# First of two routed feed-forward stages: a down projection that streams weights and router columns over token blocks

### What does this kernel compute?

```python
def _attn_ref(q, k, v, agents):
    a2k = sm(agents, k)            # softmax(scale * agents @ k^T)
    agent_v = a2k @ v
    q2a = sm(q, agents)
    return (q2a @ agent_v).astype(np.float32)

def _moe2_ref(x, w_gate, w1, w2):  # _moe_ref: logits = xn @ en.T / tau, the rest alike
    logits = x @ w_gate
    expert_idx = np.argmax(logits, axis=1)
    logits_shift = logits - logits.max(-1, keepdims=True)
    probs = np.exp(logits_shift)
    probs /= probs.sum(-1, keepdims=True) + 1e-09
    gate_w = probs[np.arange(N), expert_idx]
    for e in range(E):
        mask = expert_idx == e
        xe = x[mask]
        h = np.maximum(xe @ w1[e], 0.0)
        ye = h @ w2[e]
        out[mask] = gate_w[mask, None] * ye
    return out

def reference(**kwargs):
    x = _attn_ref(...).reshape(B * S, D)
    x = _moe_ref(x=x, ...)         # first stage, m = 0
    return _moe2_ref(x=x, ...)     # second stage, m = 1
```

### Which lines change?

Stage 1's `down` now has the form of stage 2's. Its second weights get 8 more columns per chunk, W2 times the router's weights, so that each matmul streams 136 columns and the sum of a token block holds the result and its router logits. `post` is gone; `yT` holds rows of tokens, and VectorE and ScalarE read the logits and the result from it. The extra columns are computed during the pass over V, once for each expert: eight fp32 transposes, two ScalarE copies, eight small fp32 matmuls and two VectorE operations; for that, the router's weights are divided by their largest absolute value, which goes back in as the scale of the softmax's exponential. The pass over V is written in line in place of a loop, the transposed tokens move from PSUM bank 5 to 6, and `ag`, `emb` and `e_sq` lie in other buffers.

```diff
+DW = (D + E, D)
+W_2 = tuple(FCH * dw for dw in DW)
+def attention_steps_in_line(emit):
+    for b in range(B):
+        for q in range(QUADS):
+            i, j = divmod(q - PEEL, 4)
+            emit(Unit(b * QUADS + q), (b, j, i) if 0 <= i < STEADY else None)
...
+        y_sums = ps[:, 4:6, 0:2 * DW[0]].rearrange("p b (c k) -> p b c k", k=DW[0])
+        y_rows = yT.rearrange("p (c k) -> p c k", k=DW[0])
...  GpSimd
+            pool.wait_ge(g_max, 1)
+            pool.partition_all_reduce(wgm[:, 1:2], wgm[:, 0:1], P, bass.bass_isa.ReduceOp.max).then_inc(g_all, 1)
...
+                    if w:
+                        wait_apart(pool, (g_tps, e + 1))
                     w_load(pool, 0, w, e + 1)
...  ScalarE, pass over V
+                if trip is not None and trip[1] == 0:
+                    act.wait_ge(g_tps, trip[2] + (trip[0] * STEADY + 2))
+                    for k in range(2):
+                        last = act.activation(kT[:, k, :], ps[:, k, :], ACT.Copy)
+                    last.then_inc(g_tsb, 1)
...  ScalarE, stage 1
-                    act.activation(yT, ps[:, 4, :], ACT.Copy).then_inc(f.ysb, 1)
+                    act.activation(yT.rearrange("p (b n) -> p b n", b=2), ps[:, 4:6, 0:2 * DW[0]], ACT.Copy).then_inc(f.ysb, 1)
...
-                        square(1, lambda c: ps[:, 6, c * D:(c + 1) * D], 4, 18, s + 1)
+                        square(1, lambda c: y_rows[:, c, 0:D], 4, 18, s + 1, f.ysb)
...  VectorE, pass over V
+            def gate_columns(e):
+                sums = ps[:, 2, 0:FCH * E].rearrange("p (c e) -> p c e", e=E)
+                high, low = (w_second(e * W_E[0], part)[:, :, D:D + E] for part in range(2))
+                dve.wait_ge(g_ps, e + 1)
+                dve.wait_ge(FF[0].wsc[1], e + 1)
+                ch(TS(high, sums, wsc[:, 5:6], None, ALU.mult))
+                ch.wait()
+                STT(low, sums, wsc[:, 5:6], high, ALU.mult, ALU.subtract).then_inc(g_done, 1)
...  VectorE, stage 1
-                    raw = ps[:, 7, 0:4 * E].rearrange("p (c e) -> p c e", e=E)
+                    raw = y_rows[:, :, D:D + E]
...
-                    dve.wait_ge(r.x, s + 1)
+                    dve.wait_ge(f.ysb, s + 1)
...  TensorE, pass over V
+                if trip is not None and trip[1] == 0:
+                    e = trip[2] + trip[0] * STEADY
+                    pe.wait_ge(FF[0].wld[1], e * 16 + 16)
+                    if e:
+                        pe.wait_ge(g_done, e)
+                    for c in range(FCH):
+                        last = tr(ps[:, c // 4, c % 4 * P:(c % 4 + 1) * P], w_staged(0, 1, e)[:, c, :], ident[:, :])
+                    last.then_inc(g_tps, 1)
+                if trip is not None and trip[1] == 2:
+                    e = trip[2] + trip[0] * STEADY
+                    pe.wait_ge(g_unit, 1)
+                    pe.wait_ge(g_tsb, e + 1)
+                    for c in range(FCH):
+                        last = mm(ps[:, 2, c * E:(c + 1) * E], kT[:, c // 4, c % 4 * P:(c % 4 + 1) * P], wg[:, :],
+                                  start=True, stop=True)
+                    last.then_inc(g_ps, 1)
...  TensorE, stage 1 (post and the old down of m == 0 are taken out)
+                def down(s, ew, c):
+                    dw = DW[m]
+                    wh = W[:, bass.ds(ew + (W_M[m] + 2 * F + c * dw), dw)]
+                    wl = W[:, bass.ds(ew + (W_M[m] + 2 * F + W_2[m] + c * dw), dw)]
                     if c == 0:
-                        pe.wait_ge(r.rows, s + 1)
+                        pe.wait_ge(*((f.ysb, s) if m == 0 else (r.rows, s + 1)))
                     pe.wait_ge(f.hlo, s * FCH + (c + 1))
                     for t in range(4):
-                        out, at = ps[:, 4, t * D:(t + 1) * D], slice(t * P, (t + 1) * P)
-                        mm(out, hh[c][:, at], wh, start=c == 0 and t == 0, stop=False, skip_group_check=True)
+                        out, at = (y_sums[:, t // 2, t % 2, :] if m == 0 else ps[:, 4, t * D:(t + 1) * D]), slice(t * P, (t + 1) * P)
+                        first = c == 0 and t % (2 if m == 0 else 4) == 0
+                        mm(out, hh[c][:, at], wh, start=first, stop=False, skip_group_check=True)
                         mm(out, hh[c][:, at], wl, start=False, stop=False, skip_group_check=True)
                         last = mm(out, hl[c][:, at], wh, start=False, stop=c == FCH - 1, skip_group_check=True)
...  body: order of a group, now one for both stages
-                    post(s)
-                    if m == 0:
-                        down(s + 1, ew, 0)
                     x_transposes(s + 1, 1 - j, s * 8 + (16 if j == 0 else 24))
-                    if m == 0:
-                        down(s + 1, ew, 1)
                     for c in range(4, FCH):
-                        if m == 1 and c == 4:
+                        if c == 4:
                             pe.wait_ge(f.hlo, (s + 1) * FCH + 1)
                         up(s, j, ew, c)
-                        if m == 1 and c == 4:
+                        if c == 4:
                             down(s + 1, ew, 0)
                             down(s + 1, ew, 1)
                         down(s + 1, ew, c - 2)
...
                         if c == 6 and m == 0:
+                            pe.wait_ge(r.pos, s + 1)
                             ranks(1, 7, s + 1, 4)
```

More of the change, by code:

```diff
@@ L33 @@
 FCH = F // P
-W_E, W_M = 4 * F, 4 * F * E
+DW = (D + E, D)
+W_2 = tuple(FCH * dw for dw in DW)
+W_E = tuple(2 * F + 2 * w2 for w2 in W_2)
+W_M = (0, E * W_E[0])
 SCALE = 1.0 / float(D) ** 0.5
@@ L122, in agent_attention_and_two_routed_ffns @@
         sorted_d = [nc.dram_tensor(f"sorted{m}", [DUMP + G, ROW], fp32, kind="Internal").ap() for m in range(2)]
-        W = sb("W", [P, 2 * W_M], fp16)
+        W = sb("W", [P, W_M[1] + E * W_E[1]], fp16)
         wst = sb("wst", [P, 2 * F])
@@ L133, in agent_attention_and_two_routed_ffns @@
         prob = sb("prob", [P, 2, 4 * A])
+        ag = diff[0:A, :, :].rearrange("a s n -> a (s n)")[:, 0:B * D].rearrange("a (b d) -> a b d", d=D)
+        emb, e_sq = prob[0:E, 0, 0:D], prob[0:E, 1, 0:D]
         ident = sb("ident", [P, P])
@@ L162, in agent_attention_and_two_routed_ffns @@
         wsc = sb("wsc", [P, 10])
+        wgm = sb("wgm", [P, 4])
         wsc2 = sb("wsc2", [P, 2])
@@ L185, in agent_attention_and_two_routed_ffns @@
         hl = [carve(G, fp16) for _ in range(FCH)]
-        yT = carve(G)
+        yT = carve(4 * DW[0])
         sq = carve(4 * D)
@@ L205, in agent_attention_and_two_routed_ffns @@
         s_small = sem("s_small")
+        g_max = sem("g_max"); g_all = sem("g_all"); g_unit = sem("g_unit")
+        g_tps = sem("g_tps"); g_tsb = sem("g_tsb"); g_ps = sem("g_ps"); g_done = sem("g_done")
         s_dchain = sem("s_dchain")
@@ L307, in w_stage, with w_staged @@
             return wst[:, e % 2 * F:(e % 2 + 1) * F] if isinstance(e, int) else wst[:, bass.ds((e % 2) * F, F)]
+        def w_staged(m, w, e):
+            t = w_stage(m, w, e)
+            return t if w == 0 else t.rearrange("p (c d) -> p c d", d=D)
         def w_load(eng, m, w, e):
@@ L321, in next_part @@
             h = F if half is None else F // 2
-            return W[:, bass.ds(i * (2 * F) + (W_M + part * F + (half or 0) * h), h)]
+            return W[:, bass.ds(i * (2 * F) + (W_M[1] + part * F + (half or 0) * h), h)]
         def next_load(eng, w, e):
@@ L329, in w_part, with w_second @@
         def w_part(m, w, part, eoff):
-            return W[:, bass.ds(eoff + (m * W_M + w * 2 * F + part * F), F)]
+            if w == 0:
+                return W[:, bass.ds(eoff + part * F, F)]
+            return w_second(eoff, part)[:, :, 0:D]
+        def w_second(eoff, part):
+            return W[:, bass.ds(eoff + (2 * F + part * W_2[0]), W_2[0])].rearrange("p (c k) -> p c k", k=DW[0])
         def s_cols(u):
@@ L481, in _ @@
             pool.nop().then_inc(s_const, 1)
+            pool.wait_ge(g_max, 1)
+            pool.partition_all_reduce(wgm[:, 1:2], wgm[:, 0:1], P, bass.bass_isa.ReduceOp.max).then_inc(g_all, 1)
+            pool.sem_inc(g_tps, 1)
             def w_reduce(m, w, e):
@@ L499, in _ @@
             pool.wait_ge(FF[0].wlo[1], E)
+            pool.wait_ge(g_tps, E + 1)
             next_load(pool, 0, 0)
@@ L611, in v_step, with square @@
                                scale=SCALE).then_inc(v_prob, 1)
+                if trip is not None and trip[1] == 0:
[3 more added lines that the diff above has]
+                    last.then_inc(g_tsb, 1)
                 if trip is not None and trip[1] == 1:
                     w_high(0, 1, trip[2] + trip[0] * STEADY)
-            attention_steps(act, v_step, 0)
-            def square(r, src, nt, sums, done):
-                act.wait_ge(RT[r].x, done)
+            attention_steps_in_line(v_step)
+            def square(r, src, nt, sums, done, ready):
+                act.wait_ge(ready, done)
                 for c in range(nt):
@@ L625, in exps @@
```

(68 more changed lines are left out.)

12 lines of the change are left out of this document (3 added, 9 removed).

### What did one profiled run look like?

The page is one execution under the profiler, slowest core; times in us unless marked ns, Lnnn a source line. Parts: engine busy times, 40 slices in busy tenths (PEclk is TensorE's granted clock), DMA queues, the critical chain, the costliest instruction groups (busy, mean ns, idle before and its releaser), DMA issues.

```text
span 1591.5 us, 43322 instructions
## 1 busy us (share of the span) xinstructions
PE 1422.9 (89%) x11180; PEld 978.6 (61%) x11181; DVE 1090.4 (69%) x4722; ACT 918.0 (58%) x2577; POOL 585.9 (37%) x653
## 2 busy tenths in 40 slices
PE   5877688789579999999999999959999999999995
PEld 4766577678435555555555555437777777777774
DVE  2665489999958888888888777645555555565553
ACT  2643277677536666667666666625555555555553
POOL 2001157777723333433333332222333333333332
PEclk7888888886689999999999999969999999999998
DMA  4558633333122221222221111121111111111111
GB/s 127 175 167 225 196 94 101 106 97 90 53 94 60 61 67 53 73 59 68 61 55 40 49 44 40 41 84 48 46 48 51 45 47 44 47 47 49 50 47 31
DMA packets 76380, 118.59 MB, mean 75 GB/s; under 512 B 13999, under 2 KB 37785, under 8 KB 76329
## 3 DMA queue, kind: packets, MB, share of 16 engines
q1 hardware_dynamic: 52649, 63.22, 15.2%
q0 software_dynamic: 22528, 52.65, 10.6%
q10 hardware_dynamic: 1152, 2.13, 0.4%
HBM read 77.59 MB, written 41.54 MB: 75 GB/s over the span
## 4 chain that ended last, share of the span: by engine, by line
PE 65%; DVE 19%; issue 8%; DMA 3%; ACT 2%; POOL 1%; DVEq 1%; SPq 0%; ACTq 0%; POOLq 0%
PE ps L1419 9%; PE ps L1421 9%; PE ps L1420 9%; PE ps L1430 5%; PE ps L1431 5%; PE ps L1432 5%; PE ps L1445 4%; PE ps L1447 4%; PE ps L1446 4%; PE ps L1397 3%; PE ps L1286 3%; PE ps L1411 2%; DMA wst<-in_moe_w 2%; DVE arena L1197 1%; PE ps L1408 1%
## 5 line engine op out<-in xcount | busy, mean ns | idle before, releaser
L1197 DVE SCALAR_TENSOR_TENSOR arena<-ps,arena 128x512 f16<-128x512 f32 x736 | 493.3, 686 | 233.8 <-ACT arena L705 221.5
L705 ACT ACTIVATE arena<-ps 128x512 f16<-128x512 f32 x736 | 434.3, 603 | 361.5 <-PE ps L1421 356.0
L514 POOL DMA_INDIRECT sorted<-arena,posi x368 | 360.1, 979 | 451.3 <-DVE posi L973 327.6
L514 POOL DMA_INDIRECT out<-arena,posi x188 | 183.0, 973 | 349.5 <-DVE posi L1178 296.8
L1419 PE MATMUL ps<-arena,W 128*128 128x512 f16 x736 | 281.0, 382 | 8.3 <-issue 4.2
L1421 PE MATMUL ps<-arena,W 128*128 128x512 f16 x736 | 280.9, 382 | 0.0
L1420 PE MATMUL ps<-arena,W 128*128 128x512 f16 x736 | 280.9, 382 | 0.0
L1430 PE MATMUL ps<-W,arena 128*128 x1472 | 260.8, 219 | 4.1 <-ACT arena L694 2.1
L1432 PE MATMUL ps<-W,arena 128*128 x1472 | 260.8, 219 | 0.0
L1431 PE MATMUL ps<-W,arena 128*128 x1472 | 260.7, 219 | 0.0
L1430 PEld LDWEIGHTS ps<-W,arena 128*128 128x128 f16 x1472 | 144.0, 98 | 37.0 <-issue 4.8
(11 more groups left out here) (213 smaller groups left out, 2273.2 us busy)
## 6 DMA issues: line engine op xcount, KB each, us to landing
arena<-sorted SPq DMA_DIRECT2D x96, 260.0 KB, 2.6
wst<-in_moe_w POOLq DMA_DIRECT2D x32, 512.0 KB, 4.8
kring<-in_k SPq DMA_DIRECT2D x44, 256.0 KB, 3.0
vring<-in_v SPq DMA_DIRECT2D x44, 256.0 KB, 3.6
kring<-in_q SPq DMA_DIRECT2D x44, 256.0 KB
sorted<-arena,posi POOLq DMA_INDIRECT x368
out<-arena,posi POOLq DMA_INDIRECT x188, 2.2
sorted<-padrow SPq DMA_DIRECT2D x9, 260.0 KB, 3.7
```

What stands on the lines that cost most here:

```text
L514: pool.indirect_dma_start(target, bass.IndirectOffsetOnAxis(ap=posi[0:n, slot, c:c + 1], axis=0), rows[slot][0:n, c, 0:width], None, bound ...
L705: act.activation(hh[c], ps[:, c % 4, :], ACT.Relu).then_inc(f.hhi, 1)
L1197: STT(hl[c], ps[:, c % 4, :], 0.0, hh[c], ALU.max, ALU.subtract).then_inc(f.hlo, 1)
```

### How fast was the old version?

| | |
|---|---|
| time, median of 3 | 1594.28 us |
| the profiled execution | 1593.15 us, span 1591.5 us |
| TensorE matmul busy | 1422.9 us (89%) |
| TensorE weight load busy | 978.6 us (61%) |
| VectorE busy | 1090.4 us (69%) |
| ScalarE busy | 918.0 us (58%) |
| GpSimd busy | 585.9 us (37%) |
| chain that ended last | TensorE 65%, VectorE 19%, issue 8%, DMA 3% |

### What happened to the run time?

The kernel now needs 0.98% less time.

The kernel after takes 1576.97 us (median of 4, 1576.33 to 1582.7) against 1593.68 us for the kernel before (median of 4): 16.7 us or 1.0% less, ratio 0.9902 (95% interval 0.9878 to 0.9927). The profiled execution is the slowest of the four, 1582.7 us with a span of 1581.0 us, so the differences of its parts sum to 10.5 us and not to 16.7.

What follows compares the result with a forecast made beforehand. The prediction took TensorE to limit both feed-forward stages, with VectorE stopping the gain in stage 1's first 32 groups. It summed 1594 - 25 (stage 1) + 6 (pass over V) = 1575 us and forecast 1574 us, range 1554 to 1593.

Steps and rivals of the forecast that it cites:

- TensorE's work in a group: Stage 1 after the change: 11.04 us as in stage 2, plus 0.32 for added columns and 0.1 for ranks, about 11.5 us.
- VectorE stops the gain in the first 32 groups: Stage 1: VectorE's work of 12.2 us (conversions) and 11.4 us (maximum) a group holds these groups at 12.1 us.
- the allowance for coupling: Stage 1, first 32 groups: coupling included, 12.1 us a group is expected in place of VectorE's mean of 11.8 us.
- The groups' starting point: Stage 1 before the change: 12.5 us a group over all 46, giving gains of 32 x 0.4 + 14 x 0.9 = 25 us.
- The pass over V: Router columns add about 3 us an expert on TensorE, 24 us in all; much falls into idle time, so 6 us charged.
- strongest way to the other side: Stage 1's first 32 groups stay at 12.5 us, the last 14 give 8, V's pass takes 15 more: 1601 us; slower 0.13.
- The sum: Whole kernel: 1594 us less 25 gained in stage 1 plus 6 in the pass over V is 1575 us; 1574 us predicted.

### Why the prediction came out right in sum, and where its terms were off

The prediction was 1574 us, faster, and the kernel takes 1576.97 us, 16.7 us less than before. The main cause is that stage 1 no longer transposes its result and multiplies it by the router's weights on TensorE: stage 1 is 29.5 us shorter in the profiled executions, and with that work put back on TensorE, unread, it grew by 37.1 us, the whole kernel to 1614.96 us. The pass over V, where the router columns are now computed, gives about 20 us of it back (23.7 us in the profiled execution); without computing the columns it took 72.8 us, as before. That the total came within 3 us is in part luck: the pass cost some 14 us more than predicted, stage 1 gave 4.5 us more, and the stretch ahead of the pass gave 3 to 9 us that no term had.

- **TensorE's work in a group: right.** The prediction took stage 2's 11.04 us a group, added 0.32 us for eight more columns in 96 matmuls and 0.1 us for the router's ranks, and came to 11.5 us. The groups without weight preparation went from 12.17 to 11.42 us. Putting the removed transposes and products back raised them by 1.28 us, to 12.70. The 96 short matmuls that start 59.1 ns apart take 0.5 us more than the 24 long ones, 0.215 us apart (starts at 920.02, 920.24 and 920.45 us in the kernel before), that they replace (5.67 against 5.16 us), and 1.25 - 0.5 = 0.75 us is what such a group gained. The spacing of the short matmuls is 59.1 ns after the change; in stage 2 of the kernel before it was (1202.20 - 1200.25) / 35 = 55.7 ns, so eight columns in 96 matmuls cost 96 x 3.4 ns = 0.33 us. "TensorE: Matmul & The Clock Gate" of the Trainium skill, section "Wait — 56ns, not 53.3ns?", has N / 2.4 GHz + about 2.5 ns for a matmul once the array is warm, by its rule an estimate of 59.2 ns for 136 columns; the trace's 59.1 ns, at a granted clock of 1.00, agrees.
- **VectorE stops the gain in the first 32 groups: right, with one of its two sizes off.** The prediction expected 12.1 us a group there, from 12.2 and 11.4 us of VectorE's own work and 0.3 us for coupling; two groups take 12.53 + 11.78 us, a mean of 12.15, where TensorE needs 11.42. The 12.2 us held (12.53 less a wait of 0.29), but the 11.4 us, which no row gave, is 11.78, and the allowance for coupling covered it. In the group of 11.78 us VectorE waits for no other engine, and that group gained nothing (11.80 before). With the maximum over new weights cut to 64 of 512 columns (one execution) two groups fell only from 24.31 to 23.91 us, since VectorE then waited 0.84 us for a chunk behind ScalarE's conversion of weights; with the conversion also moved later, they took 23.2 us. VectorE's limit has ScalarE's order close behind it. What the change gave here, 0.94 us for two groups, came as a shorter wait of VectorE for ScalarE (1.25 to 0.29 us); how much of that is due to ScalarE's own 0.63 us wait for the router's products and how much to earlier `up` matmuls is open.
- **The groups' starting point: somewhat off.** The prediction used one mean of 12.5 us a group before. In truth it was 25.25 / 2 = 12.6 us in the first 32 and 12.17 us in the others, so most of the late groups gave 0.75 and not 0.9 us each; with the larger gains of their first and last ones the 14 gave 12.0 us, against 12.6 predicted. The first group, which runs while the stage fills, went from 16.47 to 13.72 us, which no term had; it took 15.12 us in the kernel before with its pass over V in line, and 15.07 us in the kernel after without the computing of the columns, so not all of that is the change's. The sum was 25 us predicted, 29.5 us measured.
- **The pass over V: mis-sized, the step that failed.** The prediction charged 6 us, on the ground that much of TensorE's 24 us of new work would fall into idle time. (At the price it named, 1.25 us for four transposes and four products, the work comes to 2.5 us an expert and 20 us in all; the trace after has 1.1 to 1.3 us for the transposes and 1.95 us for the products of an expert, about 25 us in all, so the figure was near and the idle time was the error.) The pass went from 72.8 to 96.5 us in the profiled execution; three more executions with the same pass took 92.2 to 94.0, so the usual price is about 20 us. With the columns' computing taken out, the pass took 72.8 us again. The prediction read 25 us of idle time of TensorE from a stretch of 83 us that began 8 us ahead of the pass; in the pass itself it was idle 17.9 of 73 us (busy 55.1). And that idle time took up little of the work: at a like granted clock of 0.92, adding 26 us of work to TensorE lengthened the pass by 19 us. The timeline of the kernel after shows what it is in series with: an expert's maximum, transposes, copies, conversion, products and column writes follow each other across VectorE, TensorE and ScalarE, in one case from the maximum at 134.49 us to the next expert's at 144.72 us. ScalarE waits there 3.26 us for the transposes, VectorE 3.48 us for ScalarE's conversion behind them, and 1.72 us for the products. The period of an expert rose from between 7.1 and 8.5 us to between 9.2 and 11.3 us, while the share of the DMA engines fell from 0.73 to 0.57. With ScalarE's two copies moved a step later, its wait for the transposes in the whole pass fell from 24.4 to 3.9 us, the pass to 87.4 us, and VectorE's wait for the products rose from 13.8 to 26.2 us. The in-line form has no part in it: in the kernel before it changed the pass from 72.8 to 71.9 us. The prediction's strongest way to the other side had 15 us for this pass, nearer to what was measured than its own 6.
- **Ahead of the pass over V: not foreseen.** The profiled execution gained 4.9 us there. It goes along with the new reduction of the router's weights at the start, as the last section tells, which no run isolates. It hid part of the miss in the pass over V.
- **The sum.** 1594 - 25 + 6 is 1575, and 1574 us was forecast; the 1 us changes nothing.

Open is how the 15 us that remain in the pass over V with the copies a step later divide into TensorE's added time and the waits around it; no run separates them.

### What carries over to other kernels?

Idle time of an engine absorbs new work only where that work is not in series with the steps that the idle time waits for; take the period of the serial chain before and after, not the busy share, and read the idle time from the stretch itself (here 18 us, not 25). Where an engine's saved work meets a second engine near its limit, the saving shows in full only in the groups without that engine's extra work, so price the kinds of groups apart, and look at the third engine's order before counting on relief of the second. A product that follows a linear stage can ride along as extra streamed columns: here 3.4 ns in each of 96 matmuls, 0.33 us a group, against 1.25 us a group for its own transposes and small fp32 products. But the columns have to be computed once, and that took back about 20 of the 29.5 us; without that work the kernel ran 1548.88 us (one execution, with a group less in stage 2).

### What did the runs show of the hardware that was not expected?

The first all-partition reduction of GpSimd holds up whatever waits for it. In the kernel before, its operand was ready at 32.9 us, and it ran at 39.55 us; VectorE, ScalarE and TensorE stood behind it (timeline, several engines):

```profile
31.72 1.22 DVE L770 TENSOR_REDUCE wsc<-wst 128x1 f32 x1
39.55 0.38 POOL L485 PARTITION_ALL_REDUCE wsc<-wsc  x1 [19.81 <-issue]
...
39.96 0.15 DVE L802 TENSOR_SCALAR wsc<-wsc 128x1 f32<-128x1 f32 x1 [6.37 <-POOL wsc L485]
...
40.93 1.15 ACT L575 ACTIVATE W<-wst,wsc  x1 [7.60 <-DVE wsc L807]
```

TensorE, behind ScalarE, stood idle 8.01 us, until 42.61 us. Its granted clock was 1.00 from 32.0 to 34.6 us, before it stopped, and 0.50 (the 1.2 GHz level) from 42.6 to 47.0 us, so the stop also cost slower matmuls behind it.

In the kernel after, a reduction for the router's weights comes first, while nobody waits for it, and the weights' own follows its operand at once:

```profile
23.00 0.38 POOL L510 PARTITION_ALL_REDUCE wgm<-wgm  x1 [6.22 <-issue]
...
30.79 1.22 DVE L816 TENSOR_REDUCE wsc<-wst 128x1 f32 x1
32.23 0.35 POOL L516 PARTITION_ALL_REDUCE wsc<-wsc  x1 [6.62 <-DVE wsc L816]
```

"GPSIMD Engine Reference" of the Trainium skill, section "2.1 Instruction dispatch", says that the first call of a freshly loaded kernel pays a load of about 6 us that no instruction in the profile shows; the delay of 39.55 - 32.94 = 6.6 us ahead of the first reduction agrees. Two MODIFY_POOL_CONFIG records of the same source line, 0.01 us each, mark where the delay begins: they stand at 33.3 us in the kernel before, 6.2 us ahead of the reduction, and at 17.2 us in the kernel after, 5.8 us ahead of the one at 23.00 us. The pass over V began at 113.0 and 111.4 us in the two profiled executions without the early reduction (the kernel before and its in-line form), and at 103.6 to 108.1 us in the six with it. No run changed the early reduction alone, so its share of these microseconds is read from the traces and not isolated.
